# Attention feeding a SoLU MLP: tile 0's first matmul three slots later, x of two tiles split pair by pair, roundings and loads moved to other engines

**Profile.** The page is one execution under the profiler, slowest core; times in us unless marked ns, Lnnn a source line. Parts: engine busy times, 40 slices in busy tenths (PEclk is TensorE's granted clock), DMA queues, the critical chain, the costliest instruction groups (busy, mean ns, idle before and its releaser), DMA issues.

```text
span 456.3 us, 5993 instructions
## 1 busy us (share of the span) xinstructions
PE 427.0 (94%) x2152; PEld 318.4 (70%) x2152; DVE 272.8 (60%) x425; ACT 258.5 (57%) x296; POOL 178.3 (39%) x206
## 2 busy tenths in 40 slices
PE   5788885997999999999999988999999999999997
PEld 1233343665776768787787868678778778889997
DVE  6879887868655855655556564474575541454440
ACT  5978886678765675466554644576466532122211
POOL 2065851861682662551725508048061003220000
PEclk9999999899999999999999998999999999999999
DMA  7845441342443222221322302322210000000001
GB/s 238 231 129 161 144 141 55 95 153 59 119 118 103 78 89 71 80 88 30 116 60 79 98 22 77 100 71 90 77 38 18 0 36 35 2 0 37 17 36 52
DMA packets 25758, 36.97 MB, mean 81 GB/s; under 512 B 4224, under 2 KB 23936, under 8 KB 25728
## 3 DMA queue, kind: packets, MB, share of 16 engines
q1 hardware_dynamic: 25728, 36.59, 26.2%
HBM read 31.07 MB, written 5.51 MB: 80 GB/s over the span
## 4 chain that ended last, share of the span: by engine, by line
PE 80%; DVE 7%; ACT 4%; POOL 4%; issue 3%; DMA 1%; SPq 0%; POOLq 0%; DVEq 0%; ACTq 0%
PE pv_ps L696 15%; PE h_ps L726 8%; PE h_ps L728 7%; PE h_ps L727 7%; PE out_ps L760 7%; PE out_ps L761 6%; PE out_ps L762 6%; PE s_ps L684 6%; PE s_ps L685 6%; PE s_ps L740 3%; ACT p L417 3%; DVE inv_rows L543 1%; DVE x_ring L556 1%; PE pv_ps L762 1%; PE pv_ps L761 1%
## 5 line engine op out<-in xcount | busy, mean ns | idle before, releaser
L417 ACT ACTIVATE p<-s_ps,cap_sb 112x896 f32<-112x896 f32 x96 | 96.4, 1005 | 88.9 <-PE s_ps L685 76.9
L527 DVE TRANSPOSE_TENSOR_REDUCE tile_sum<-p 128x28 f32<-128x896 f32 x96 | 105.7, 1105 | 49.4 <-ACT p L423 49.2
L423 ACT ACTIVATE p<-p,cap_sb 112x896 f32<-112x896 f32 x96 | 109.1, 1137 | 3.0
L696 PE MATMUL pv_ps<-p,v 112*64 112x448 f32 x384 | 78.6, 552 | 0.0
L726 PE MATMUL h_ps<-win_hi,x_lo 128*128 128x512 f32 x144 | 59.8, 415 | 9.9 <-POOL x_lo L364 9.4
L760 PE MATMUL out_ps<-wout_hi,lnt_lo 128*128 128x384 f32 x176 | 61.9, 351 | 2.9 <-ACT out_rows L462 2.9
L684 PE MATMUL s_ps<-q_mix,k_lo 128*112 128x448 f32 x144 | 53.9, 375 | 7.1 <-ACT p L417 7.1
L761 PE MATMUL out_ps<-wout_lo,lnt_hi 128*128 128x384 f32 x176 | 60.0, 341 | 0.0
L762 PE MATMUL out_ps<-wout_hi,lnt_hi 128*128 128x384 f32 x176 | 60.0, 341 | 0.0
L728 PE MATMUL h_ps<-win_hi,x_hi 128*128 128x512 f32 x144 | 56.5, 392 | 0.0
L727 PE MATMUL h_ps<-win_lo,x_hi 128*128 128x512 f32 x144 | 56.4, 391 | 0.0
(11 more groups left out here) (93 smaller groups left out, 621.1 us busy)
## 6 DMA issues: line engine op xcount, KB each, us to landing
q_raw<-qT SPq DMA_DIRECT2D x72, 112.0 KB, 2.6
k_raw<-kT SPq DMA_DIRECT2D x72, 112.0 KB, 2.7
v<-vP SPq DMA_DIRECT2D x48, 112.0 KB, 2.3
out<-out_rows SPq DMA_DIRECT2D x28, 192.0 KB, 1.9
solu<-w_in SPq DMA_DIRECT2D x6, 512.0 KB, 3.5
out_rows<-w_out SPq DMA_DIRECT2D x8, 384.0 KB, 3.8
x_ring<-qT SPq DMA_DIRECT2D x6, 224.0 KB, 3.5
x_ring<-kT SPq DMA_DIRECT2D x6, 224.0 KB, 3.6
```

Source lines behind the costliest of these rows:

```text
L417: act.activation(p[group % PROBS][0:QT, :, :], score_bank(group)[0:QT, :, 0:S], ACT.Tanh, scale=cap_sb[0:QT, 3:4]).then_inc(tanh_done, 1)
L423: act.activation(rows, rows, ACT.Exp, bias=cap_sb[0:QT, 4:5], scale=cap_sb[0:QT, 1:2]).then_inc(exp_done, 1)
L527: dve.tensor_reduce(tile_sum[:, g, :], p[group % PROBS][:, :, :].rearrange("p e (b j) -> p (e b) j", j=32), AX.X, ALU.add, apply_transpose ...
L696: last = pe.matmul(pv_ps[e * D:(e + 1) * D, 0:S], v[n % 2][:, e, g, :], probs[0:QT, e, :], start=(g == 0), stop=(g == NQ - 1))
```

**Timings so far.**

- time, median of 3: 462.29 us (459.39 to 462.73)
- the profiled execution's own time: 458.13 us
- its span in the profile: 456.3 us
- TensorE (PE) busy: 427.0 us, 94%
- VectorE (DVE) busy: 272.8 us, 60%
- ScalarE (ACT) busy: 258.5 us, 57%
- GpSimd (POOL) busy: 178.3 us, 39%

**Computes.**

```python
def _attn_ref(q, k, v, cap):
    scores = np.matmul(q, k.transpose(0, 1, 3, 2)) / np.sqrt(q.shape[-1])
    scores = cap * np.tanh(scores / cap)
    scores = scores - np.max(scores, axis=-1, keepdims=True)
    attn = np.exp(scores)
    attn = attn / (np.sum(attn, axis=-1, keepdims=True) + 1e-09)
    return np.matmul(attn, v)

def _moe_ref(x, w_in, w_out, g_ln):                  # x: 1792 x 768
    h = x @ w_in                                     # 768 x 1024
    e = np.exp(h - np.max(h, axis=-1, keepdims=True))
    solu = h * (e / (np.sum(e, axis=-1, keepdims=True) + 1e-09))
    mu = np.mean(solu, axis=-1, keepdims=True)
    var = np.mean((solu - mu) ** 2, axis=-1, keepdims=True)
    ln = (solu - mu) / np.sqrt(var + 1e-06) * g_ln
    return ln @ w_out                                # 1024 x 768
```

**Modification.**

- Each chunk of tile 0's first matmul comes three slots later, its two halves of columns mostly in two consecutive slots; the last chunk comes in slot 28, not 27. Rounds 1 and 2 start one slot earlier (28, 40) and have 12 slots each.
- Pair by pair, GpSimd now rounds and splits x for tiles 0 and 1 together (256 columns, not 128); ScalarE no longer rounds x of tile 1, nor does GpSimd split it later in one piece.
- Tile 1's h goes to the second score bank, free after slot 27; tile 0's transposes go to the h bank.
- The last four roundings of w_out are GpSimd's, not ScalarE's.
- In a slot that also has a copy of an output, ScalarE rounds x after that copy, not before it.
- The first pair's k, and cap after it, are loaded through ScalarE's queue.

```diff
-ROUND = [None, 29, 41, 52, 58, 64, 70, 76, 83, 90, GROUPS]
+ROUND = [None, 28, 40, 52, 58, 64, 70, 76, 83, 90, GROUPS]
-IN_TILE_0 = [8, 12, 16, 20, 24, 27]
+IN_TILE_0 = {11: [(0, 0)], 12: [(0, 1)], 15: [(1, 0)], 16: [(1, 1)], 19: [(2, 0)], 20: [(2, 1)], 23: [(3, 0)], 24: [(3, 1)],
+             26: [(4, 0)], 27: [(4, 1)], 28: [(5, 0), (5, 1)]}
...
         def h_of(t):
-            return s_ps[0] if t > TAIL and t % 2 else h_ps
+            return s_ps[1] if t == 1 else s_ps[0] if t > TAIL and t % 2 else h_ps
+
+        def lnt_ps(t):
+            return h_ps if t == 0 else s_ps[1]
...
-            load_plain(0)
-            sp.dma_start(cap_sb[:, 0:1], cap).then_inc(cap_in, 16)
+            sp.dma_start(plain(0)[0], qT[0:2].rearrange("h d s -> (h d) s")).then_inc(plain_in[0], 16)
...
-            def split_x0(c, slot):
-                hi, lo = (a[:, c, :] for a in x_halves(0))
+            def split_x01(c, slot):
+                hi, lo = (a[:, :, c, :] for a in (x_hi, x_lo))
+                x = x_ring[:, c, 0:2 * TT].rearrange("p (j n) -> p j n", n=TT)
...
-                if slot + 1 in ROUND[1:TAIL]:
+                if slot + 1 in ROUND[2:TAIL]:
                     split_x(ROUND.index(slot + 1), slot)
...
-                if slot in WOUT_SLOT and slot < FIRST_BATCH:
+                if slot in WOUT_SLOT:
                     round_wout(WOUT_SLOT.index(slot), slot)
...
+            act.dma_start(plain(0)[1], kT[0:2].rearrange("h d s -> (h d) s")).then_inc(plain_in[0], 16)
+            act.dma_start(cap_sb[:, 0:1], cap).then_inc(cap_in, 16)
...
-                if slot in WOUT_SLOT and slot >= FIRST_BATCH:
-                    round_wout(WOUT_SLOT.index(slot))
-                if slot + 2 in ROUND[1:TAIL]:
-                    round_x(ROUND.index(slot + 2))
                 if t is not None and s == TURN[length][0]:
                     round_lnt(t - 1, 0)
                     round_lnt(t - 1, 1)
                 if t is not None and s == OUT_0_ENDS[length]:
                     copy_out(t - 1, 0)
+                if slot + 2 in ROUND[2:TAIL]:
+                    round_x(ROUND.index(slot + 2))
...
             def mlp_in(t, n, chunks):
                 hi, lo = x_halves(t)
-                if t == 0:
-                    pe.wait_ge(x0_split, chunks[0] + 1)
-                    pe.wait_ge(win_split, chunks[0] + 1)
-                elif chunks[0] == 0:
-                    if n == 0:
-                        pe.wait_ge(x_split, t)
+                if t < 2:
+                    pe.wait_ge(x01_split, chunks[-1] + 1)
+                    pe.wait_ge(win_split, chunks[-1] + 1)
+                if chunks[0] == 0 and t > 0:
+                    if n == 0 and t > 1:
+                        pe.wait_ge(x_split, t - 1)
                     if t > TAIL + 1:
                         pe.wait_ge(solu_ready, t - 1)
                     elif t == TAIL + 1:
                         pe.wait_ge(tanh_done, GROUPS)
+                    elif t == 1:
+                        pe.wait_ge(tanh_done, FIRST_BATCH)
+                    elif t == 2:
+                        pe.wait_ge(lnt_split, 2)
                     else:
                         pe.wait_ge(solu_ready, t)
...
-                if slot in IN_TILE_0:
-                    c = IN_TILE_0.index(slot)
-                    mlp_in(0, 0, (c,))
-                    mlp_in(0, 1, (c,))
+                for c, half in IN_TILE_0.get(slot, ()):
+                    mlp_in(0, half, (c,))
```

More of the change, by code:

```diff
@@ L33 @@
 PLAIN = PAIRS_PER_BATCH
-ROUND = [None, 29, 41, 52, 58, 64, 70, 76, 83, 90, GROUPS]
+ROUND = [None, 28, 40, 52, 58, 64, 70, 76, 83, 90, GROUPS]
 TAIL = len(ROUND) - 1
-IN_TILE_0 = [8, 12, 16, 20, 24, 27]
+IN_TILE_0 = {11: [(0, 0)], 12: [(0, 1)], 15: [(1, 0)], 16: [(1, 1)], 19: [(2, 0)], 20: [(2, 1)], 23: [(3, 0)], 24: [(3, 1)],
+             26: [(4, 0)], 27: [(4, 1)], 28: [(5, 0), (5, 1)]}
 IN_0 = {6: {(0, 0): (0, 1), (0, 1): (2, 3), (1, 0): (4, 5)},
         7: {(0, 0): (0, 1), (0, 1): (2, 3), (1, 0): (4, 5)},
[1 row of a table removed]
         12: {(0, 0): (0, 1), (1, 0): (2, 3), (2, 0): (4, 5)}}
-TURN = {6: (1, 1), 7: (1, 1), 11: (2, 1), 12: (2, 1)}
+TURN = {6: (1, 1), 7: (1, 1), 12: (2, 1)}
 IN_1 = {6: {(1, 1): (0,), (2, 0): (1, 2), (2, 1): (3, 4), (3, 0): (5,)},
         7: {(2, 0): (0, 1), (2, 1): (2, 3), (3, 0): (4, 5)},
[1 row of a table removed]
         12: {(3, 0): (0, 1), (4, 0): (2, 3), (5, 0): (4, 5)}}
@@ L57 @@
          12: {(9, 0): (0, 1, 2), (10, 0): (3, 4, 5), (11, 0): (6, 7)}}
-OUT_0_ENDS = {6: 4, 7: 4, 11: 7, 12: 8}
-IN_ENDS = {6: 3, 7: 3, 11: 4, 12: 5}
-H_SLOT = [IN_TILE_0[-1]] + [ROUND[t] + IN_ENDS[ROUND[t + 1] - ROUND[t]] for t in range(1, TAIL)]
+OUT_0_ENDS = {6: 4, 7: 4, 12: 8}
+IN_ENDS = {6: 3, 7: 3, 12: 5}
+H_SLOT = [max(IN_TILE_0)] + [ROUND[t] + IN_ENDS[ROUND[t + 1] - ROUND[t]] for t in range(1, TAIL)]
 WIN_SLOT = [3, 7, 11, 15, 19, 23]
@@ L104, in build @@
         x_ring = sb("x_ring", [128, DC, RING])
-        x_hi = [sb(f"x_hi{j}", [128, DC * TT], F32R) for j in range(2)]
-        x_lo = [sb(f"x_lo{j}", [128, DC * TT], F32R) for j in range(2)]
+        x_hi = sb("x_hi", [128, 2, DC, TT], F32R)
+        x_lo = sb("x_lo", [128, 2, DC, TT], F32R)
         win_hi = sb("win_hi", [128, DC * DF], F32R)
@@ L161, in build @@
         wout_split = sem("wout_split")
-        x0_rounded = sem("x0_rounded")
-        x0_split = sem("x0_split")
+        x01_rounded = sem("x01_rounded")
+        x01_split = sem("x01_split")
         x_rounded = sem("x_rounded")
@@ L192, in x_halves @@
         def x_halves(t):
-            return tuple(a[t % 2][:, :].rearrange("p (c n) -> p c n", n=TT) for a in (x_hi, x_lo))
+            return tuple(a[:, t % 2, :, :] for a in (x_hi, x_lo))
         def plain(n):
@@ L353, in split_x @@
                 pool.wait_ge(qk_split, splits_before(slot))
-                pool.wait_ge(x_rounded, t)
+                pool.wait_ge(x_rounded, t - 1)
                 pool.tensor_tensor(lo, x_tile(t), f32(hi), ALU.subtract).then_inc(x_split, 1)
-            def split_x0(c, slot):
-                hi, lo = (a[:, c, :] for a in x_halves(0))
+            def split_x01(c, slot):
+                hi, lo = (a[:, :, c, :] for a in (x_hi, x_lo))
+                x = x_ring[:, c, 0:2 * TT].rearrange("p (j n) -> p j n", n=TT)
                 if splits_before(slot) > 0:
@@ L361, in split_x0 @@
                 pool.wait_ge(x_ready, c + 1)
-                pool.tensor_scalar(hi, x_tile(0)[:, c, :], 1.0, 1.0, ALU.mult, ALU.mult).then_inc(x0_rounded, 1)
-                pool.wait_ge(x0_rounded, c + 1)
-                pool.tensor_tensor(lo, x_tile(0)[:, c, :], f32(hi), ALU.subtract).then_inc(x0_split, 1)
+                pool.tensor_scalar(hi, x, 1.0, 1.0, ALU.mult, ALU.mult).then_inc(x01_rounded, 1)
+                pool.wait_ge(x01_rounded, c + 1)
+                pool.tensor_tensor(lo, x, f32(hi), ALU.subtract).then_inc(x01_split, 1)
             def inverse_root(t, slot):
@@ L391, in _ @@
                     if slot == NQ * c + 6:
-                        split_x0(c, slot)
+                        split_x01(c, slot)
                 for n in range(PLAIN, PAIRS):
@@ L424, in exp @@
                                scale=cap_sb[0:QT, 1:2]).then_inc(exp_done, 1)
[L426 to L429, removed]
             def round_x(t):
@@ L453, in round_lnt @@
                 act.copy(lnt_of(t, g)[0],
-                         s_ps[1][:, g, :].rearrange("p (c n) -> p c n", n=TT)).then_inc(lnt_rounded, 1)
+                         lnt_ps(t)[:, g, :].rearrange("p (c n) -> p c n", n=TT)).then_inc(lnt_rounded, 1)
             def copy_out(t, n):
@@ L550, in scale_x @@
                 if n == 2 * PAIRS_PER_BATCH:
-                    dve.wait_ge(x0_split, DC)
-                    dve.wait_ge(x_split, 3)
+                    dve.wait_ge(x01_split, DC)
+                    dve.wait_ge(x_split, 2)
                 if n == 3 * PAIRS_PER_BATCH:
-                    dve.wait_ge(x_split, 6)
+                    dve.wait_ge(x_split, 5)
                 dve.wait_ge(inv_step, 3 * n + 3)
@@ L601, in split_lnt @@
                 hi, lo = lnt_of(t, g)
-                dve.tensor_tensor(lo, s_ps[1][:, g, :].rearrange("p (c n) -> p c n", n=TT), f32(hi),
+                dve.tensor_tensor(lo, lnt_ps(t)[:, g, :].rearrange("p (c n) -> p c n", n=TT), f32(hi),
                                   ALU.subtract).then_inc(lnt_split, 1)
@@ L734, in transpose_ln @@
                 for g in range(2):
-                    if t == 0:
-                        pe.wait_ge(tanh_done, FIRST_BATCH)
-                    else:
+                    if t > 0:
                         pe.wait_ge(lnt_split, 2 * (t - 1) + g + 1)
                     for c in range(4 * g, 4 * g + 4):
-                        last = pe.transpose(s_ps[1][:, g, (c % 4) * TT:(c % 4 + 1) * TT],
+                        last = pe.transpose(lnt_ps(t)[:, g, (c % 4) * TT:(c % 4 + 1) * TT],
```

**Forecast.** The prediction took TensorE to bound the kernel from about 80 us on, and a loop of waits the first 80 us. Its terms, 5.5 + 2 + 1 + 0.5 - 2 = 7 us, gave 455.3 us, range 450.5 to 460 us.

**After the run.** Run time went down by 3.0%.

The changed kernel takes 448.02 us (446.97 to 449.35) against 462.51 us for the kernel before, measured on the same chip: a ratio of 0.9695, 95% interval 0.9636 to 0.9755, or 14.5 us. The profiled execution took 448.46 us with a span of 446.7 us, which is 9.6 us less than the profiled span before.

A forecast was written before the change was run, and what follows sets the result against it.

The forecast's parts named there:

- the sum: Whole kernel: 5.5 (loop) + 2 (turn) + 1 (clock) + 0.5 (loads) - 2 (tile 0's last chunk) = 7 us gained.
- term for the clock: Turn into the second batch: 1 us gained, as the clock fell to 0.83 right behind TensorE's idle stretch there.
- turn into the second batch: TensorE idles 5.5 us of 10, 3.4 us in one wait for a tanh; 2 us gained, 1 us for the clock.
- loads on another queue: Loads of k and cap through the other queue: perhaps half a microsecond gained.
- the loop of the first batch: First 80 us: a pair falls from 10.4 us to about 9.4 us, 5.5 us gained over the loop.
- ScalarE's relief: Turn into the second batch: the 0.72 us rounding of x that holds up a tanh moves away; 2 us gained.
- the two slots left for tile 0's softmax and norm: Tile 0's last chunk in slot 28, transposes in slot 30: two slots where there were four; 2 us charged.
- The way to a slower kernel: VectorE keeps the loop's old length and TensorE idles 5.5 us more: about 468 us; chance of slower by over 1%: 0.08.

The follow-up runs named there:

- the first experiments: Kernel before with ScalarE copying an output before rounding x: 455.5 us against 461.94 us; changed kernel with that order put back: 452.09 us.

**Why the prediction was right in its direction and wrong in its size.**

The forecast was faster, by 7 us, to 455.3 us with a range of 450.5 to 460 us. The time is 448.02 us, 14.5 us less than before and below the range.

**The main cause of the gain is two waits that the change removes: TensorE's wait for GpSimd's split of x, five times in the first batch, and one wait for the copy of an output, held up in ScalarE's queue. The lower clock that followed such waits makes the gain larger in a typical execution.** With tile 0's first five chunks put back in their old slots the changed kernel takes 454.59 us, 6.6 us more; with ScalarE's old order put back it takes 452.09 us, 4.1 us more. The order alone, made in the kernel before, gives 455.5 against 461.94 us.

**The step that failed is the sum: it had no term for the move of the rounding of x behind the copy of an output (worth 4.1 to 6.4 us), and its term for the clock, 1 us, was several us too small.** What the sum counted and what the profiles show, in us gained; the last column sets the changed kernel against a second profiled execution of the kernel before, of 463.77 us, nearer to its median:

| part | counted | first profile | second profile |
|---|---|---|---|
| first batch, slots 8 to 25 | 5.5 | 5.64 | 5.95 |
| turn into the second batch, slots 25 to 60, with the clock there | 2 - 2 + 1 | -0.30 | 3.89 |
| copy of an output, slots 74 to 76, with the clock there | nothing | 4.30 | 5.67 |
| loads on another queue, up to slot 0 | 0.5 | -0.26 | -0.44 |
| all, up to the tanh of slot 95 | 7 | 9.65 | 15.31 |

The 0.2 to 0.3 us that the rows leave open lie between slots 60 and 74.

**Right: the loop of the first batch.** The prediction read a loop of 10.4 us a pair, through VectorE's scaling of x, GpSimd's split and TensorE's wait for it, and gave 5.5 us for breaking it. From slot 8 to slot 25 the tanhs took 43.85 us before and take 38.21 us now, 5.64 us less. A pair costs 9.04 us (slots 9 to 25: 36.14 us for four pairs), near the 9.05 us of TensorE's own work that the prediction worked out, where it allowed 9.4 us.

**Wrong: a term that was not in the sum.** The move of the rounding of x behind the copy of an output got no term. It removes 2.7 us of TensorE waiting between the tanhs of slots 74 and 76 and the lower clock behind it: there the gain grows by 4.30 us. The page before showed the 2.9 us that TensorE idled for ScalarE's copy of the output, and the list of waits put 2.7 us of it in one wait; the code showed which two instructions change places. By the code the stall happens once, because only there does a round's x need the last pair of its batch in the very slot of the copy. The Trainium skill, "PSUM — Partial Sum Buffer", section "Engine vs sequencer instructions", says that ScalarE's queue is strictly first in, first out. The trace agrees: before the change the copy started at 274.70 us, behind a rounding that had idled ScalarE for 2.60 us.

**Wrong: the clock, counted as 1 us.** The profiled executions differ by 9.7 us, the medians by 14.5 us; the other 4.8 us lie in the clock. The prediction took a sum from a profiled execution of 458.13 us at a mean granted clock of 0.992 and subtracted it from a median of 462.29 us, as if both were the same kind of execution. They were not: in the seven executions of the kernel before that stood beside the first experiments, six took 461.09 to 463.63 us at a clock of 0.978 to 0.981, and one took 457.95 us at 0.992; seven beside the later ones took 458.00 to 463.42 us at 0.992 to 0.978. A second profile of the unchanged kernel, of 463.77 us, had the same waits within 0.3 us and TensorE at half clock for longer behind them, 20.5 us in all and not 6.8 us. The changed kernel, with fewer stalls, ran at 0.989 to 0.996. Executions at the same mean clock of 0.992 take the clock out of the comparison, as far as a mean can:

| kernel | us, executions at a mean clock of 0.992 |
|---|---|
| before | 458.13, 457.95, 458.00 |
| before, ScalarE's order changed | 454.39, 454.69 |
| before, order and later chunks | 449.81, 450.31 |
| changed, tile 0's first five chunks in their old slots | 453.93 |
| changed, ScalarE's order put back | 451.60, 451.89, 452.29 |
| changed, w_out on ScalarE | 448.95 |
| changed | 448.46 |

At this clock the parts add up: 3.5 us for the order (458.03 to 454.54 in the kernel before, 451.93 to 448.46 in the changed one) and 6.1 us for all the rest (458.03 to 451.93) make the 9.6 us of both. Of the rest, the later chunks are 4.5 us (454.54 to 450.06) or 5.5 us (453.93 to 448.46, one execution each). At the clocks of typical executions they add up less well: 6.4 us for the order alone and 9.85 us for all the rest make 16.3 us, where both together make 14.5 us. A likely reason is that either part alone already lifts the clock (to 0.985 to 0.992 with the order alone, 0.984 to 0.992 with the rest alone); but the medians are sure only within some 2.6 us, so this isn't shown.

**Even in one execution, by other parts than those counted: the turn into the second batch.** The prediction gave it 2 us for ScalarE's relief and charged 2 us for the two slots left for tile 0's softmax and norm. Against the first profile the gain is 5.38 us at slot 25 and 5.08 us at slot 60, so the turn came out even; but the second profile of the kernel before took 4.19 us longer there, with 13.7 us at the lower clock and not 3.4 us, and against it the changed kernel gains 3.89 us. That the two terms cancelled is luck. The relief was misread too: before, the tanh that TensorE waited 3.4 us for stood not only behind the rounding of x (0.72 us) but first behind the exp of tile 0's h, which started at 77.00 us after ScalarE had idled 2.01 us for VectorE's maximum of h. The last chunk in slot 28 puts that exp behind this tanh (69.87 us, the exp 75.20 us). With the order and the later chunks changed alone, the exp and the rounding still stand before it, and TensorE waits 2.7 us. The new waits in the changed kernel are 2.0 us for the split of the last pair's x, which VectorE makes ready only at 69.75 us, and 2.3 us for the last part of w_out. With w_out's last roundings back on ScalarE the second wait is still 1.8 us and the time 448.16 us, so no gain or cost of that move shows. The parts of the change at the turn (tile 1's h in its own bank, its x split by GpSimd, the last chunk in slot 28) are worth 1.6 us at a clock of 0.992 (450.06 to 448.46, with w_out and the loads among them); no run takes them apart.

**Wrong and small: the loads on another queue**, for which half a microsecond was counted. The tanh of slot 0 started at 5.96 us before and 6.22 us after; in the kernels with the new loads it ranges from 5.83 to 6.22 us, in those with the old ones from 5.78 to 6.05 us. No gain shows.

**The way to a slower kernel did not come about.** The prediction feared that VectorE, already at 8.7 us of 10, would keep the loop at its old length. VectorE was busy 41.13 of 48 us in the loop and did not; it only makes x lag behind the scores, which three slots of distance allow.

**What to carry to other kernels.**

List every wait of the bounding engine before predicting, also the short ones late in the span, and look for each line of the diff that moves one of the two instructions involved: a move of two lines in an in-order queue was worth 3.5 us at equal clock and 4.1 to 6.4 us in the medians here. Keep a consumer a few steps behind its producer when both share an engine that others wait for; the wait costs not only itself but all that stands behind it. Before subtracting a sum from a median, compare the profiled execution's time and mean clock with those of the timed ones.

**What the runs showed of the hardware.**

A wait of TensorE did not have one price. The same 2.7 us wait for an output's copy cost 2.9 us where the clock stayed at full speed behind it, 4.3 us where TensorE ran at half clock for 3.4 us, and 5.7 us where it did so for 6.8 us (time from the tanh of slot 74 to that of slot 76: 8.43 us without the wait; 11.36, 12.73 and 14.10 us with it, in the changed kernel with the old order and in two executions of the kernel before).

Where TensorE ran at the lower of its two levels, 1.2 GHz rather than 2.4 GHz, the matmuls of 512 columns in the MLP followed one another every 0.43 us instead of 0.23 us. In all eight profiles these stretches came behind time in which TensorE had stood idle, wholly or in part; not every such wait was followed by one, as the 2.9 us case shows. The Trainium skill, "TensorE: Matmul & The Clock Gate", section "What's actually happening", says that the gate knows only these two states, and that the number of slow matmuls at the start of one kernel varies from run to run. The two levels agree with the traces; what varies here lies in the middle of the kernel, where two executions with equal waits differ by 5.7 us of 456.3 us, 1.2%.
